# Leaving out 23 filler products at the start of a one-core attention and feed-forward kernel

## What was changed

The two groups of fillers ahead of the turning of w are left out: 8 transposes of the 128x128 identity and 15 of its 4x4 corner. The waits and all other fillers stay.

```diff
-    WARM_START, WARM_FEW, WARM_TURNS = 8, 15, 4
+    WARM_TURNS = 4
...
             pe.wait_ge(masks_made, 2)
-            warm(WARM_START, [bank[2][:, j * P:(j + 1) * P] for j in range(4)])
             few = ident[0:PAIRS, 0:PAIRS]
-            for i in range(WARM_FEW):
-                nc.tensor.transpose(bank[2][0:PAIRS, 0:PAIRS], few, few)
             pe.wait_ge(rows_set, 2)
             pe.wait_ge(w_loaded, 16)
             nc.tensor.transpose(bank[0][:, 0:PAIRS], w_rows, few)
```

## The computation

```python
for t in range(S):
    kt, vt, rt = (k[:, :, t], v[:, :, t], r[:, :, t])
    cur = np.einsum('bhd,bhe->bhde', u[None] * kt, vt)
    y[:, :, t] = np.einsum('bhd,bhde->bhe', rt, state + cur)
    state = w[None, :, :, None] * state + np.einsum('bhd,bhe->bhde', kt, vt)
...
h = x @ w_in
r = np.maximum(h, 0.0)
g = r * r
return (g @ w_out).astype(np.float32)
...
a = x @ w_a
b = x @ w_b
return (a * b @ w_out).astype(np.float32)
```

## The kernel as it stood

| | before |
|---|---|
| median of 3 runs | 890.32 us (889.55 to 891.01) |
| profiled execution, its own time | 890.83 us |
| its span | 889.1 us |
| TensorE busy | 880.8 us (99%), 6848 matmuls |
| VectorE busy | 545.6 us (61%) |
| ScalarE busy | 364.2 us (41%) |
| GpSimd busy | 270.5 us (30%) |
| chain that ended last | TensorE 96% |
| granted TensorE clock | full in all 40 slices |

### One profiled run, no edit

The page is one execution under the profiler, slowest core; times in us unless marked ns, Lnnn a source line. Parts: engine busy times, 40 slices in busy tenths (PEclk is TensorE's granted clock), DMA queues, the critical chain, the costliest instruction groups (busy, mean ns, idle before and its releaser), DMA issues.

```text
span 889.1 us, 16971 instructions
## 1 busy us (share of the span) xinstructions
PE 880.8 (99%) x6848; PEld 754.1 (85%) x6848; DVE 545.6 (61%) x748; ACT 364.2 (41%) x593; POOL 270.5 (30%) x304
## 2 busy tenths in 40 slices
PE   8999999999999999999999999999999999999998
PEld 7788888888888888888888888998888999888998
DVE  8678656555555555433645687764778765677532
ACT  4534333333233333334434554344454344455332
POOL 7356322223222231020003444342253332342041
PEclk9999999999999999999999999999999999999999
DMA  9987536635355241023005121125122023120013
GB/s 153 183 147 145 95 48 126 95 69 94 53 82 104 29 72 55 1 72 124 1 1 178 54 71 45 36 63 178 54 72 63 19 65 105 54 71 22 14 46 81
DMA packets 184028, 67.57 MB, mean 76 GB/s; under 512 B 148493, under 2 KB 182414, under 8 KB 183950
## 3 DMA queue, kind: packets, MB, share of 16 engines
q1 hardware_dynamic: 176496, 61.18, 31.2%
q10 hardware_dynamic: 7454, 5.31, 2.5%
HBM read 52.69 MB, written 9.44 MB: 70 GB/s over the span
## 4 chain that ended last, share of the span: by engine, by line
PE 96%; DVE 1%; POOL 1%; issue 1%; ACT 0%; ACTq 0%; DMA 0%; DVEq 0%; POOLq 0%
PE banks L856 21%; PE banks L988 10%; PE banks L986 10%; PE banks L987 10%; PE banks L883 8%; PE banks L884 7%; PE banks L887 7%; PE banks L1034 6%; PE banks L1040 6%; PE banks L1035 6%; PE banks L774 1%; PE banks L750 1%; PE banks L787 1%; PE banks L720 1%; PE banks L797 1%
## 5 line engine op out<-in xcount | busy, mean ns | idle before, releaser
L856 PE MATMUL banks<-xT,weights 128*128 128x512 f32 x864 | 211.7, 390 | 0.8 <-DVE weights L412 0.8
L856 PEld LDWEIGHTS banks<-xT,weights 128*128 128x128 f32 x864 | 161.8, 188 | 34.8 <-DVE weights L412 1.3
L1574 DVE TENSOR_TENSOR partial<-banks,partial 128x512 f32<-128x512 f32 x144 | 98.5, 690 | 77.7 <-PE banks L988 77.3
L1239 ACT ACTIVATE partial<-banks 128x512 f32<-128x512 f32 x144 | 86.2, 599 | 132.7 <-PE banks L988 129.0
L1436 DVE TENSOR_TENSOR g_lo<-banks,g_hi 128x512 fp32r<-128x512 f32 x94 | 65.0, 692 | 115.1 <-ACT g_hi L1100 115.0
L1100 ACT ACTIVATE g_hi<-banks 128x512 fp32r<-128x512 f32 x94 | 56.4, 600 | 147.6 <-PE banks L887 108.3
L883 PE MATMUL banks<-g_hi,weights 128*128 128x512 f32 x288 | 114.8, 399 | 0.0
L884 PE MATMUL banks<-g_hi,weights 128*128 128x512 f32 x288 | 112.2, 390 | 0.0
L986 PE MATMUL banks<-x_parts,factor_slots 128*128 128x512 f32 x264 | 102.7, 389 | 0.0
L988 PE MATMUL banks<-x_parts,factor_slots 128*128 128x512 f32 x264 | 102.7, 389 | 0.0
L987 PE MATMUL banks<-x_parts,factor_slots 128*128 128x512 f32 x264 | 102.7, 389 | 0.0
(11 more groups left out here) (146 smaller groups left out, 1461.4 us busy)
## 6 DMA issues: line engine op xcount, KB each, us to landing
stage<-in_moe_w_a SPq DMA_DIRECT2D x18, 384.0 KB, 3.3
stage<-in_moe_w_b SPq DMA_DIRECT2D x18, 384.0 KB, 3.2
out_raws<-in_moe_w_out SPq DMA_DIRECT2D x36, 192.0 KB, 2.4
rkv<-in_v SPq DMA_DIRECT2D x24, 192.0 KB, 4.4
x_dram<-stage SPq DMA_DIRECT2D x6, 768.0 KB, 3.5
xT<-x_dram SPq DMA_DIRECT2D x6, 768.0 KB, 5.9
xT<-y_pad SPq DMA_DIRECT2D x22, 144.0 KB, 2.8
stage<-in_moe_w_out ACTq DMA_DIRECT2D x13, 192.0 KB, 3.8
```

The costliest lines, as they stand in the source:

```text
L856: return nc.tensor.matmul(hid[f % 2][:, :], w_part(kt), xT[:, q, x_part, kt, :], start=start, stop=stop)
L1239: nc.scalar.activation(partial[:, q % 2, to, :], round_banks[q % 2][at][:, :], ACT.Copy)\
L1574: nc.vector.tensor_tensor(part, round_banks[q % 2][at][:, :], part, ALU.add).then_inc(summed, 1)
```

## On the chip

New time over old: 1.003, so close to no change.

The kernel became slower: 892.51 us (median of 14 executions, 890.55 to 895.21) against 889.76 us (14, 889.13 to 891.01); ratio 1.003, 95% interval 1.002 to 1.004. The executions of the changed kernel also spread wider than those of before.

The account below looks back on a forecast made before the run. TensorE, busy 880.8 of 889.1 us, was taken to bound the kernel. The terms summed to 890.3 + 0 - 0; the forecast was put at 890.6 us because some runs might show a loss, range 889.4 to 892.3 us.

Parts of the forecast that it names:

- The fillers lie beside two loads, 0 us of the path: First 5 us: the 23 fillers run while w and u load; removing them cuts 2.49 us of TensorE work, 0 us of path.
- The rise of the clock is owed to the later work, not to the fillers: TensorE runs at about half speed until some 12.8 us; work behind 6.44 us, not fillers ending 2.4 us earlier, raises it.
- Then the sum is 890.3 + 0 - 0: Whole kernel: from 890.3 us before the change, leaving out the fillers adds 0 us and saves 0 us.
- Nothing behind has much slack, and 0.8 us of waiting for weights could take up part: Behind 13.4 to 17.7 us: little slack for a 1.5 to 2 us loss; TensorE's later 0.8 us wait could absorb part.
- The strongest way to the other side: TensorE pieces at 13.4 to 17.7 us: clock rises about 3 us later, costing 1.5 to 2 us; 892.1 us; slower's chance 0.18.

## Looking back

### Why the prediction was wrong

The main cause: leaving out the 23 fillers shortens TensorE's instruction list by 46 instructions, and with it moves every boundary of the 256-instruction blocks in which the list is refilled by DMA. In the changed kernel's trace TensorE then idles 0.91 and 1.74 us for refills at 18.2 and 21.1 us, where it had idled once, for 1.25 us; this makes 1.2 of the 2.6 us by which its span is longer. What shows that it is the instructions' number and not their work: with 23 tiny 4x4 products in the fillers' place (same length, 0.71 us of work in place of 2.49) the kernel took 890.38 us beside 890.30 us for the kernel before, and with 8 of them, so 30 instructions fewer, it took 892.46 us; with the 8 large fillers kept and the 15 small left out (also 30 instructions fewer, 1.97 us of work) it took 892.80 us beside 889.92 us; with the 23 fillers replaced by five long products, and four later ones by two (work kept, 40 instructions fewer) it took 891.81 us beside 889.92 us. One run does not fit by length alone: with the 23 fillers replaced by 46 fulfilled waits (same length, no work, first product 1.8 us later) the kernel took 891.45 us beside 889.92 us, and its trace, of its fastest execution, doesn't show why.

Point by point:

- "The fillers lie beside two loads, 0 us of the path" held as far as it goes. The first kept product started at 4.27 us after and 4.31 us before.
- "The rise of the clock is owed to the later work, not to the fillers": the second half held. The 32 products of line 750 that start at 11 us took 0.95 us after and 1.13 us before, so the clock did not rise later without the fillers; with no work of TensorE at all until 6.1 us (46 fulfilled waits in the fillers' place) the two sets of line 750, from 12.35 us on, took 0.7 us each, at full speed. Which later work it is owed to was not tried.
- "Then the sum is 890.3 + 0 - 0" is the step that failed. It counted what fillers do as work and not what they are as instructions. The wait of 1.2 us "<- issue" in line 774 stood in the waits of before, and the prediction didn't ask what the engine was waiting for. The term left out is 1.22 us by the start of line 856 (28.42 against 27.20 us), and more behind it: 2.75 us in the medians. The base was also 0.5 us high: 890.32 us was the median of 3 executions, that of 14 is 889.76 us.
- "Nothing behind has much slack, and 0.8 us of waiting for weights could take up part": in the changed kernel's trace that wait was still there (0.8 us in two pieces), so it took up nothing. In two other traces a lag of 1.0 and 1.35 us had shrunk to nothing and to 0.27 us by 42 us.
- The strongest way to the other side (slower, 892.1 us, by a clock that rises later) came near the time by another road, which is luck. The clock has a smaller part. Of the 14 executions of the changed kernel, the 10 with a mean granted clock of 0.999 or 1.000 have a median of 891.57 us, the 4 with 0.996 to 0.998 one of 893.89 us. So some 1.8 of the 2.75 us are there without such a loss of clock, and 2.3 us more come in executions with one. The kernel before had 2 such executions of the 43 beside the experiments. That a fall of the clock follows a refill gap is seen in one trace (23 small products: idle 1.45 us, then 1.2 GHz from 22 to 25.5 us, which cost 1.2 us); three gaps as long or longer, one of them the changed kernel's 1.74 us, were not followed by one. So for the changed kernel it is argued, not shown.

Why a shift matters at all: from the beginning of one block to the engine's going on in the next, the visible refills took 3.5 to 4.7 us (0.5 to 1.7 us until the packet starts, 0.9 to 1.8 us for it, and 1.3 to 1.5 us until the products go on); only the one for block 449 of the changed kernel took longer, 7.1 us. A block is named here by its first instruction. A block of large products lasts far longer than that: in the kernel before block 1217 lasted from 40.9 to 54.1 us. But a burst of an attention unit is 128 small products, exactly 256 instructions, in 1.88 us. If a block begins with the burst, the next is wanted right behind it and TensorE idles 1.25 to 1.53 us (both kernels that are 30 instructions shorter); in the kernel before and in the changed one the block that meets this burst holds large products too, lasts 4.3 and 3.5 us, and there is no gap. In the attention of the first block of tokens, several such bursts follow each other, and there the gap depends on how early the block ahead begins. Before, block 449 began at 16.80 us, ahead of eight transposes of r (line 720, about 1 us); after, it was reached at 18.00 us, behind them, and its own refill came late too.

What stays open: of the 2.6 us between the two spans, 1.22 us are the refills in front. The rest appears in three steps: 0.2 us between 37 and 42 us (two waits for weights in place of one), 0.4 us at 52 us, and 0.8 us at 126 us, where loads of r that SyncE issued 3.3 us later than before held up VectorE by 1.06 us and it TensorE by 0.57 us. The trace of the kernel with the 8 large fillers kept has the same chain (VectorE waits 1.26 us for the loads of r, TensorE 0.8 us for VectorE, 1.0 us lost); that with 8 small fillers does not. Whether these steps follow from the refills or from something else that moved was not isolated. All of this compares single executions, and those traced are 1.0 us (changed) and 0.9 to 1.1 us (before) above their medians. Why the packet of block 449 started 4.6 us behind the beginning of its predecessor in this trace, against 1.3 to 2.2 us in the seven other kernels, was not tried either; a fuller DMA is not shown as the reason, since the share of the DMA engines between 12 and 16 us was 1.4 to 1.5 after and 1.3 to 1.5 before (packets overlap on an engine, so a share can pass 1).

### What to carry to other kernels

An instruction that nobody needs still has a place in the list. Before taking instructions out of (or putting them into) an engine's stream that has bursts of very short instructions, look for waits "<- issue" in the middle of a loop and count whether they stand a multiple of 256 instructions apart: if so, an edit ahead of them moves them to other work, and its time has to be measured against another edit of the same length. A control with the same number of the cheapest instructions (4x4 products took 35 ns each) tells whether the work or only the length matters. Fulfilled waits were a poor control here: 46 of them took 5 us and moved the front by 1.8 us.

### What the runs showed of the hardware

- TensorE's list of instructions is refilled in packets of 16 KB (54 packets, 0.88 MB), and the gaps stand multiples of 256 instructions apart: in all eight traces, every idle time of TensorE over 0.5 us that the profile puts down to nothing, between its first kept product and its last, stands behind instruction 449, 705 or 1985.
- A refill is not always hidden: 3.5 to 4.7 us from the beginning of a block until the next can run, against 1.88 us for 256 instructions of small products.
- A fulfilled semaphore wait on TensorE took about 0.11 us (46 of them filled the time from 1.1 to 6.1 us); a 4x4 filler, two instructions, 0.035 us (15 in 0.52 us).
- Idle of 1.45 us behind products of 48 and 64 columns was followed, in one trace, by a fall of the granted clock from 2.4 to 1.2 GHz for about 3.4 us, which cost 1.2 us. After idle of 1.46, 1.53 and 1.74 us in three other traces the clock stayed full.
